# Attended values moved by DMA into the layout of the MLP, denominators applied behind them, and V multiplied ahead of the transposes in two steps of three

## The diff under test

The product with V is still copied out, by ScalarE, into `OT`. SyncE's queue then moves its two halves by DMA to the rows of their head in a layout with channels on partitions, for two heads a tile (`move`). The row sums of a head are turned by one transpose (`turn_sums`), VectorE makes denominators and their inverse on 6x128, and a DMA writes them to HBM and another reads them back, spread over 64 partitions (`rden_to_rows`, `rden_to_all`). GpSimd adds the halves, multiplies by the inverse and splits into high and low part for batch 0 (`complete`); for batch 1 the result is copied into `Xlate`, and split by ScalarE and VectorE as before, now out of SBUF. `turn`, `scale_o`, `sum_halves` and `x_transposes` are gone. The copy of Q's high part (`Q2`) is made by a DMA (`repeat_q`) and no longer by GpSimd. In the steps whose number isn't a multiple of three, TensorE multiplies by V ahead of the transposes. At the end of attention the first tile of the MLP is multiplied ahead of the last product with V. At the start, SyncE's queue issues its loads in another order, and ScalarE's queue writes the bit rows of head 0; the rows of GpSimd's clearing are cleared by VectorE. Five pieces of the weights (before: two) are split behind the attention.

```diff
@@ SyncE @@
+            def repeat_q(hh):
+                s = hh % 2
+                sp.wait_ge(head_split, PARTS * hh + 1)
+                if hh >= 2:
+                    sp.wait_ge(scores_ready, SCORES_START + T * (hh - 1))
+                sp.dma_start(f32(Q2[s][0:D, :]), f32(Qs[s][0:D, :])).then_inc(q2_in[s], 16)
+            def move(hh, m):
+                p, side, cols = hh // 2, slice(hh % 2 * D, (hh % 2 + 1) * D), slice(m * C, (m + 1) * C)
+                sp.wait_ge(o_copied, 2 * hh + m + 1)
...
+                sp.dma_start(main_part(p)[side, cols], OT[m][0:D, :]).then_inc(moved[m], 16)
+                sp.dma_start(lesser_part(p)[side, cols], OT[m][D:P, :]).then_inc(moved[m], 16)
+            def rden_to_rows(hh):
+                sp.wait_ge(rden_done, hh + 2)
+                sp.dma_start(rden_rows[hh, :].rearrange("(t p) -> t p", t=T), rden[:, :]).then_inc(rden_out, 16)
+            def rden_to_all(hh):
+                p, side = hh // 2, slice(hh % 2 * D, (hh % 2 + 1) * D)
+                sp.wait_ge(rden_out, 16 * (hh + 2))
...
+                sp.dma_start(Rden[p % 2][side, :], rden_rows[hh:hh + 1, :].to_broadcast([D, S])).then_inc(rden_in[p % 2], 16)
+            def during(h):
+                if h > 0:
+                    move(h - 1, 0)
+                    rden_to_rows(h - 1)
+                    move(h - 1, 1)
+                    rden_to_all(h - 1)
+                if h + 3 < HEADS:
+                    load_qk(h + 3)
+                if h + 2 < HEADS:
+                    spread_rows(h + 2)
+                    repeat_q(h + 2)
+                    sp.wait_ge(head_split, PARTS * (h + 1))
+                    load_v(h + 2, h % 2)
+                if h + 3 < HEADS:
+                    sp.wait_ge(head_split, PARTS * (h + 1) + 4)
+                    load_head(h + 3, (h + 1) % 2)
@@ the start of SyncE's queue @@
-            load_both(qk_raw, 0, qk_in)
             sp.wait_ge(planes_clear, 1)
             for a in range(4):
...
+            load_both(qk_raw, 0, qk_in)
             load_head(0, 0)
+            load_both(Pe[1], 1, qk1_in)
+            sp.wait_ge(rows_clear, 4)
             sp.dma_start(cst[:, :], consts[:, 0:P]).then_inc(consts_in, 16)
-            load_both(Pe[1], 1, qk1_in)
+            load_head(1, 1)
+            spread_rows(1)
+            load_qk(2)
             load_v(0, 0)
+            repeat_q(1)
...
-            sp.wait_ge(hash_mm, 1)
-            load_both(qk_raw, 2, qk_in)
-            sp.wait_ge(rows_clear, 4)
-            for s in range(2):
-                spread_rows(s, s)
@@ GpSimd @@
+            def complete(p):
+                big, small = main_part(p), lesser_part(p)
+                for m in range(2):
+                    pool.wait_ge(moved[m], 16 + 64 * (p + 1))
+                nc.gpsimd.tensor_tensor(small[:, :], small[:, :], big[:, :], ALU.add).then_inc(x_added, 1)
...
+                if p < KD:
+                    nc.gpsimd.tensor_tensor(small[:, :], small[:, :], Rden[p % 2][:, :], ALU.mult).then_inc(x_scaled, 1)
...
+                    hi_of(XTh[0][:, p, :], small[:, :], xt_high)
+                    lo_of(XTl[0][:, p, :], small[:, :], XTh[0][:, p, :], x_done)
@@ TensorE: steps @@
                     if n + 2 < TILES or not last:
                         pe.wait_ge(exp_done, g0 + n + 1)
                         scores((n + 2) % TILES, pair + (n + 2) // TILES)
+                    if last and n >= 3 * HC:
+                        if n < TILES - 1:
+                            times_v(pair, 2, range(HC * (n % HC), HC * (n % HC) + HC))
+                    elif n >= HC and n % HC:
+                        times_v(pair, n // HC - 1, range(2 * (n % HC), 2 * (n % HC) + 2))
                     transposes(g0 + n, n)
+                    if n % T == 1 and n > T:
+                        if hashed:
+                            pe.wait_ge(bits_made, hh0 + n // T + 2)
+                        turn_sums(hh0 + n // T - 1, (n // T - 1) % 2)
                     if first:
                         if n == 0:
                             pe.wait_ge(qk_in, 64)
                             pe.wait_ge(bits_made, 2)
-                            hash_planes(qk_raw, MISC)
+                            hash_planes(qk_raw)
...
-                        turn(cc0 + n // HC - 2)
...
-                    elif n >= HC:
-                        times_v(g0, hh0, n // HC - 1, range(2 * (n % HC), 2 * (n % HC) + 2))
+                    if n >= HC and n % HC == 0 and not (last and n >= 3 * HC):
+                        times_v(pair, n // HC - 1, range(2))
@@ TensorE: the end of attention, and the start @@
             def finish():
-                turn(cc - 2)
+                turn_sums(HEADS - 1, 1)
+                v_tile(0, 0)
                 last_times_v()
-                pe.wait_ge(x_done, START + 2 * HB)
-                for t in range(HC):
-                    x_transposes(0, t)
-                turn(cc - 1)
...
-            hash_planes(qk_raw, MISC)
-            warm(4)
+            hash_planes(qk_raw)
+            warm(24)
+            scores(0, 0)
             pe.wait_ge(bits_made, 1)
             pe.wait_ge(qk1_in, 32)
-            hash_planes(Pe[1], MISC)
-            warm(4)
-            scores(0, 0)
+            hash_planes(Pe[1])
             scores(1, 0)
@@ VectorE: steps @@
                     pt_lo(g0 + n, n)
+                    if n % T == 2 and n > T:
+                        denominators(hh0 + n // T - 1)
+                    if n % T == 3 and n > T:
+                        inverse(hh0 + n // T - 1)
@@ VectorE: the start @@
+            maximum(0, 0, first=True)
             make_bits(1, 1)
-            maximum(0, 0, first=True)
```

More of the change, by code:

```diff
@@ L99, in bucket_attention_mlp_kernel, with put_xt @@
         w_raw = [put(f"w_raw{s}", [P, 1024], F32) for s in range(2)]
-        X = put("X", [P, B, T, DM], F32)
-        Y = X
+        base_x = cursor[0]
+        Y = put("Y", [P, B, T, DM], F32)
+        end_x = cursor[0]
+        XTh, XTl, Gh, Gl, Vh, Vf, Vl = ([] for _ in range(7))
+        def put_xt(b):
+            XTh.append(put(f"XTh{b}", [P, KD, S], F32R))
+            XTl.append(put(f"XTl{b}", [P, KD, S], F32R))
+        cursor[0] = base_x
+        put_xt(0)
+        assert cursor[0] <= end_x
+        cursor[0] = end_x
+        row = S * 4
+        Xun = []
+        for half, rows in ((0, (T - 2, T - 1)), (1, (T - 2, T - 1))):
+            for k in rows:
+                cursor[0] = base_wsp + (half * T + k) * row
+                Xun.append(put(f"Xun{len(Xun)}", [P, S], F32))
+        lesser = list(Xun)
+        for half in range(2):
+            cursor[0] = base_wsp + (half * T + T - 3) * row
+            lesser.append(put(f"lesser{half}", [P, S], F32))
+        main = []
+        for k in range(KD):
+            cursor[0] = base_x + k * row
+            main.append(put(f"main{k}", [P, S], F32))
+        main += Xun
+        cursor[0] = end_x
         base_late = cursor[0]
@@ L139, in bucket_attention_mlp_kernel @@
         PTl = [put(f"PTl{s}", [P, T, C], F32R) for s in range(2)]
+        OT = [put(f"OT{s}", [P, C], F32) for s in range(2)]
+        Rden.append(put("Rden1", [P, S], F32))
+        den_part, den, rden, den_eps = (put(n, [T, P], F32) for n in ("den_part", "den", "rden", "den_eps"))
         end_b = cursor[0]
-        XTh, XTl, Gh, Gl, Vh, Vf, Vl = ([] for _ in range(7))
         for b in range(2):
@@ L252, in bucket_attention_mlp_kernel @@
         row_in = [sem(f"row_in{s}") for s in range(2)]
+        q2_in = [sem(f"q2_in{s}") for s in range(2)]
+        moved = [sem(f"moved{m}") for m in range(2)]
+        sums_turned = sem("sums_turned")
+        rden_out = sem("rden_out")
+        rden_in = [sem(f"rden_in{s}") for s in range(2)]
+        x_added, x_scaled = sem("x_added"), sem("x_scaled")
+        xt_high = sem("xt_high")
+        late_in = sem("late_in")
         scores_ready = sem("scores_ready")
@@ L327, in _ @@
         def _(sp):
-            for start in (pt_split, o_scaled, den_done, x_done, added, h_lo, w2_done):
+            for start in (pt_split, x_done, added, h_lo, w2_done):
                 sp.sem_inc(start, START)
-            sp.sem_inc(av_done, AV_START)
+            sp.sem_inc(rden_done, 1)
+            for start in (rden_out, *moved):
+                sp.sem_inc(start, 16)
             sp.sem_inc(scores_ready, SCORES_START)
@@ L556, in _ @@
                 split_qk(hh, s, first=hh == 0)
[L557 to L564, removed]
+                if hh == 1:
                     for n in range(2):
                         load_piece(n)
[L567 to L572, removed]
+                elif hh % 2:
+                    split_piece((hh - 3) // 2)
+                elif hh >= 4:
+                    complete((hh - 4) // 2)
+                split_v(hh, s)
+            for p in range(NP - 2, NP):
+                complete(p)
+            for n in range(NP - 1, PIECES):
+                if n == KD + T - 2:
```

(48 more changed lines are left out.)

286 lines of the change are left out of this document (128 added, 158 removed).

## The program it belongs to

```python
q_bucket = bits of (q @ proj > 0);  k_bucket = bits of (k @ proj > 0)      # 6 planes
mask = q_bucket[:, :, :, None] == k_bucket[:, :, None, :]
scores = np.where(mask, scale * q @ k.T, -1e9)
attn = np.exp(scores - max(scores));  attn = attn / (sum(attn) + 1e-09)
x = (attn @ v) laid out as [batch, token, head * 64 + channel]             # 2 x 768 x 512
h = np.maximum(x @ w_in, 0);  u, v = halves of h
v_n = (v - mean(v)) / sqrt(var(v) + 1e-06)
y = (u * (w_spatial @ v_n + b_spatial)) @ w_out
yn = (y - mean(y)) / sqrt(var(y) + 1e-06) * g_ln
out = y + np.maximum(yn @ w_ch1, 0.0) @ w_ch2
```

## The kernel as it stood

| what | value |
|---|---|
| time, median of 3 runs | 701.48 us (701.22 to 701.56) |
| the profiled execution | 702.44 us |
| its span in the trace | 700.6 us |
| granted TensorE clock, mean | 0.981 |
| TensorE multiplies busy | 660.5 us (94%) |
| VectorE, ScalarE, GpSimd busy | 469.8, 347.5, 349.0 us |
| chain that ended last | 80% TensorE, 9% VectorE, 7% issue |
| DMA `qk_raw<-qqT`, issue to landing | 3.2 us |
| DMA `q_raw<-qqT` and `v_raw<-v`, issue to landing | 3.4 and 2.4 us |
| DMA `out<-X`, issue to landing | 2.0 us |

### Profiler output for the unedited kernel

How to read it: one execution, slowest core, us unless ns; L and a number is a source line. 1 busy time by engine, 2 the same in 40 slices (tenths; PEclk the granted TensorE clock), 3 DMA queues, 4 the chain that set the end, 5 groups by cost and what they waited for, 6 DMA issues and landing times.

```text
span 700.6 us, 12268 instructions
## 1 busy us (share of the span) xinstructions
PE 660.5 (94%) x3696; PEld 586.4 (84%) x3696; DVE 469.8 (67%) x941; ACT 347.5 (50%) x775; POOL 349.0 (50%) x336
## 2 busy tenths in 40 slices
PE   4699999999999999999999998899999989999997
PEld 1587888888788898999889997798999779989996
DVE  2589888888888894525556488665556897555634
ACT  1488888888888895421344243422223423332210
POOL 6578877777665514000002035475558755666630
PEclk7699999999999999999999999999999999999999
DMA  7433343444223100100000011031111113112102
GB/s 209 141 118 108 117 146 110 123 124 130 84 86 118 37 0 24 61 1 1 0 1 1 1 60 61 1 120 61 60 60 61 60 76 136 62 60 74 46 1 90
DMA packets 20757, 49.57 MB, mean 71 GB/s; under 512 B 3952, under 2 KB 7664, under 8 KB 20720
## 3 DMA queue, kind: packets, MB, share of 16 engines
q1 hardware_dynamic: 19376, 43.60, 19.0%
q0 software_dynamic: 1344, 5.51, 2.5%
HBM read 44.77 MB, written 3.15 MB: 68 GB/s over the span
## 4 chain that ended last, share of the span: by engine, by line
PE 80%; DVE 9%; issue 7%; SPq 2%; ACT 1%; DMA 1%; DVEq 0%; ACTq 0%
PE bank L595 19%; PE bank L597 18%; PE bank L596 18%; PE bank L631 7%; PE bank L613 4%; PE bank L643 3%; PE bank L614 3%; PE bank L645 3%; DVE negated L1173 2%; DVE PTl L1188 2%; PE bank L654 2%; PE bank L620 1%; DVE den L1203 1%; DVE BL L1303 1%; DMA KL<-bits 1%
## 5 line engine op out<-in xcount | busy, mean ns | idle before, releaser
L1173 DVE TENSOR_SCALAR_CACHE_REDUCE negated<-bank 128x768 bf16<-128x768 f32 x96 | 91.3, 951 | 39.9 <-PE bank L614 38.7
L947 ACT ACTIVATE PTh<-bank 128x384 fp32r<-128x384 f32 x192 | 85.9, 491 | 32.6 <-PE bank L631 32.2
L1188 DVE SCALAR_TENSOR_TENSOR PTl<-bank,PTh 128x384 fp32r<-128x384 f32 x192 | 97.4, 547 | 1.8 <-ACT PTh L947 1.7
L631 PE MATMUL bank<-cst,Pe 128*128 128x128 f32 x576 | 85.3, 280 | 12.0 <-DVE PTl L1188 12.0
L952 ACT ACTIVATE Pe<-bank,neg_max 128x768 f32<-128x768 f32 x96 | 86.9, 905 | 15.6 <-DVE negated L1173 15.0
L631 PEld LDWEIGHTS bank<-cst,Pe 128*128 128x128 f32 x576 | 65.7, 141 | 29.0 <-DVE PTl L1188 18.9
L595 PE MATMUL bank<-BH,W1H 128*128 128x384 f32 x224 | 77.4, 346 | 7.6 <-DVE U4s L1334 3.5
L595 PE MATMUL bank<-W2H,Hh 128*128 128x512 f32 x192 | 76.0, 396 | 1.3 <-DVE Hl L1340 1.0
L597 PE MATMUL bank<-BH,W1L 128*128 128x384 f32 x224 | 76.5, 341 | 0.0
L596 PE MATMUL bank<-BL,W1H 128*128 128x384 f32 x224 | 76.2, 340 | 0.0
L596 PE MATMUL bank<-W2L,Hh 128*128 128x512 f32 x192 | 75.8, 395 | 0.0
(11 more groups left out here) (148 smaller groups left out, 1586.7 us busy)
## 6 DMA issues: line engine op xcount, KB each, us to landing
w_pair<-w_ch SPq DMA_DIRECT2D x16, 1024.0 KB, 4.8
q_raw<-qqT SPq DMA_DIRECT2D x16, 384.0 KB, 3.4
k_raw<-kkT SPq DMA_DIRECT2D x16, 384.0 KB, 4.1
v_raw<-v SPq DMA_DIRECT2D x16, 192.0 KB, 2.4
out<-X SPq DMA_DIRECT2D x12, 256.0 KB, 2.0
qk_raw<-qqT SPq DMA_DIRECT2D x15, 192.0 KB, 3.2
qk_raw<-kkT SPq DMA_DIRECT2D x15, 192.0 KB, 3.1
w_raw<-w_spT POOLq DMA_DIRECT2D x6, 384.0 KB, 3.6
```

Source lines behind the costliest of these rows:

```text
L631: last = nc.tensor.transpose(bank[:, PT_BANK + j, r * P:(r + 1) * P], Pe[n % 2][:, k * P:(k + 1) * P], ident)
L947: nc.scalar.activation(dst, src, ACT.Copy).then_inc(done, 1)
L1173: nc.vector.tensor_scalar(halves(negated[:, :]), bank[:, 2 * (n % 2):2 * (n % 2) + 2, 0:C], -SCALE, NO_MATCH, ALU.mult, ALU.min, accum_out ...
L1188: nc.vector.scalar_tensor_tensor(out=PTl[m][part], in0=bank[:, PT_BANK + j, 0:C].rearrange("p (k q) -> p k q", k=HC), scalar=EVERY_KEY, in ...
```

## Expected

TensorE was taken to bound the kernel where the change acts. Terms: 701.5 - 9 (heads) - 4 (end of attention) - 5 (`x_transposes`) + 2 (start) = 685.5 us, range 674 to 696, faster 0.90.

## Measured

New time over old: 1.030, so slower.

The changed kernel takes 723.93 us (715.76 to 725.5, 4 runs) and the kernel before 701.35 us: a ratio of 1.030, 95% interval 1.022 to 1.038. It is 22.6 us slower. The profiled execution took 725.5 us, its span is 723.7 us.

A forecast was written before the change was run, and what follows sets the result against it.

The forecast's parts named there:

- the term for SyncE's queue: Attention: about 13 us of issues and landings behind a head's inverse, against about 11.5 us; a stall of some 0.8 us.
- multiplying by V first would remove waits: Steady attention: most of TensorE's 10.7 us of waits for the low part should go, 0.75 us a head.
- the price of the start: Kernel start: hash rows of head 2, issued behind head 1's bit rows, land near 31.5 us; a loss of 2 us.
- a window of 11.5 us: Attention: the time the next head's scores have for SyncE's queue to get through its chain, about 11.5 us.
- TensorE's 14.1 us: Attention: what TensorE alone would allow per head, with the new transpose of the sums and some waits left.
- the 14.7 us forecast: Attention: time taken for a head with the queue's stall included, from 15.34 us before.
- a gain of 9: Attention: about 9 us gained over 14 heads at 14.7 us a head.
- The end of attention gains 4 us: End of attention: the first MLP tile fills TensorE's waits and the `turn`s are gone, about 4 us gained.
- the missing transposes of X 5 us: Behind attention: the other nine to ten `x_transposes` are gone, 5 us gained.
- On the other side: the chain grows to over 16 us, 709 us.: Slower case: slower landings add 0.8 us a head and 5 us at the start, 709 us; slower had chance 0.07.

The follow-up runs named there:

- the queue reordered: Kernel with late read back, V behind, new start, splits held: SyncE issues moves and hash rows, bit rows and Q, inverse write, V and heads, read back last; 680.62 us.

## Looking back

### Why the prediction was wrong

Forecast were 685.5 us, 16 us less than before; measured were 723.9 us, 22.6 us more. TensorE's work did shrink: with the feeding repaired a steady head takes 14.4 us, for 15.3 before. What failed first is the term for SyncE's queue, put at a stall of 0.8 us a head; with it two more: that multiplying by V first would remove waits, and the price of the start. (A head is done in six steps of 128 queries; a bit row is one of the small DMAs that carry the bucket bits to the rows of the scores.)

**The main cause is the serial chain on SyncE's queue.** The changed kernel puts, in one in-order queue, the write of the inverse denominators, a wait for its landing, its read back, and behind these the hash rows, eight bit rows and the copy of Q that TensorE needs to begin a later head. With the read back alone issued behind the copy of Q, and nothing else changed, the kernel took 699.5 us (ratio 0.9995 to the kernel before, where the change had 1.030), and TensorE's wait of 15.1 us for `Q` between 60 and 250 us was gone. So that wait and that read, in that place, are worth 21 us by the ratios and 24 us by the times, the whole net loss. The queue stood 28.2 us for the landing in that stretch; the read's own issue takes 0.47 us a head. That it is the wait and not the read is read from the trace; no run moved the one without the other. What still parts those 699.5 us from the forecast of 685.5 is in the other terms below.

**Step by step:**

- *"The queue's chain is some 13 us and leaves a stall of 0.8 us a head."* The mechanism was right, the term mis-sized. In the head whose chain was read out it takes 16.6 us, from the end of the inverse at 157.64 us to the landing of Q at 174.21. I had priced both landings by other, quicker ones: 2.0 us for a write of 3 KB, measured 2.91 here and up to 6.2 us in another head; 2.4 us for the copy of Q, measured 5.15 us from its issue in this chain (2.7 in the median). These two differences make the whole 3.6 us. TensorE then waited 3.67 us for this head. The sum was also worked out wrongly: 13 us against a window of 11.5 us leaves 1.5 us and not 0.8, which on top of TensorE's 14.1 us is 15.6 us a head, a small loss, and about 698 us in place of 685.5. So the forecast's own terms didn't promise a gain in attention. In this head the window was in truth 12.9 us. A head takes 16.38 us instead of the 14.7 us forecast (15.33 before), which makes a loss of 14 us over 13 heads out of a gain of 9. The two heads behind them lose another 7 us, by the same queue: TensorE waits 4.7 us for Q there, and with the read back issued late they take as long as before, within 1 us.

- *"V ahead of the transposes removes most of TensorE's 10.7 us of waits."* Wrong in sign. In the kernel before, this order alone made the time 710.6 us, 10 us more: TensorE's waits for the low part grew from 10.7 to 14.8 us. Two waits a head of about 0.4 and 0.3 us became one of 1.0 to 1.1 us, and it stands in a step where V stays behind the transposes. My reading, which no run isolates, is that TensorE reaches the transposes later, so that the low part which the next ones need comes later by as much. A wait of an engine isn't won by giving it other work first when that work delays what the wait is for. Nor was the order needed for the gain: with V behind and the queue reordered, TensorE's waits for the low part were 3.0 us between 60 and 250 us, where they had been 10.0 before the change. In the changed kernel, undoing the order gave about 6 us, though the two intervals overlap. With the read back issued late it gave 2, and with the whole queue reordered none (680.6 and 680.4 us).

- *"The start loses 2 us."* Right in mechanism, too small. The load of the hash rows of head 2 stands behind eight bit rows, lands at 34.4 us where 31.5 was forecast, and TensorE waits 7.1 us. V of head 0 stands behind the same rows, which holds up GpSimd's split of head 1. Head 1 begins 7.5 us later than before. With both loads moved ahead of the rows, the kernel with the read back late and V behind took 7 us less (691.3 for 698.3). With the hash rows alone moved, in the changed kernel, nothing was gained: TensorE then waited 4.9 us for the split of head 1.

- *"The end of attention gains 4 us, the missing transposes of X 5 us."* The first gained 2.5 us (the changed kernel is behind by 28.2 us at the last maximum, by 25.7 at the second V tile). The second gained 2.6 us net. Of it, 5.5 us came behind the first multiply by `WspH`, the start of the mixing over the tokens, and 2.9 us were lost ahead of it, by a cost that I had put at nothing: the splits of five weight pieces, of which two had been left before, now run beside VectorE's normalisation of V. Three normalisations took 2.0 to 2.6 us each and not 0.54 us. Moving two splits there in the kernel before, without any other change, cost 5 us (705.0); holding them back in the kernel with the read back late, V behind and the start repaired gave 6 us (691.3 to 684.8).

- *"On the other side: the chain grows to over 16 us, 709 us."* That was the right rival, with 0.07 for its side. It had the chain to within 0.6 us and still fell 15 us short, since it left out the last two heads (7 us), took the full 9 us of gains at the end (5 came), and had 2 to 3 us too little each for the heads and the start. Its price was partly luck: by the window of 11.5 us a chain of 16 us stalls every head by 4.5 us, not by 0.8. Measured were 1.05 us a head in the mean, and they weren't even: from head 4 to head 8 every second head stalled by some 3.5 us and the ones between not at all.

**What the change is worth:** with the queue reordered, V behind, the start repaired and the splits held back, it takes 680.6 us, 2.9% less than before (2.6 to 3.2%). A head is down to 14.4 us in the steady part, for which I had taken 14.1 us as TensorE's own limit; TensorE is busy 98% of the time there. The gain forecast was there, and was given back in feeding.

**What stays open:** why V first costs 10 us in the kernel before. With two thirds of ScalarE's scaling left out it still costs 6 us, with VectorE's denominators out of the way 8.5 us. In the repaired kernel it costs nothing. With the reciprocal left out there too, the two orders differ by 3.9 us, so a common limit may hide a part; which limit, no run shows.

### What to carry to other kernels

When a change moves work from engines to DMA, write down the in-order queue as if it were an engine: every issue with its 0.3 to 0.8 us, every wait for a landing, and what the next block of work needs from behind it; then order it by deadline, and put waits for landings last. Price a landing by the slowest row of a busy stretch, not by an idle one. And see which operations of GpSimd slide into a new neighbourhood of VectorE when other work is taken away ahead of them.

### What the runs showed of the hardware that I had not expected

**VectorE beside GpSimd.** In the changed kernel a normalisation of 128x512 took 0.54 us alone and up to 2.61 us beside GpSimd's splits. The three slow ones (1.96, 2.61 and 2.60 us) each began behind the start of a split and ended 0.3 us behind its end. Denominators of 128x3 with two operands in SBUF took 0.16 us in the median and up to 1.54 us in the kernel before; getting them off the path there (behind the low part) made that kernel 0.85% faster, 695.0 us, with no work removed. The Trainium skill, "SBUF — State Buffer", section "Who interferes with whom", says that an instruction of VectorE in a two-port mode and one of GpSimd exclude each other: whichever is issued first keeps the shared ports for its whole length, and the other blocks fully. It also says that an instruction of VectorE with two inputs in SBUF contends with one of GpSimd that reads SBUF. The traces agree in the waiting, by the 0.3 us above; whether the normalisation runs in a two-port mode, no run here shows.

**TensorE's clock behind a stall.** In the changed kernel the granted clock fell behind some long waits. Columns: stretch, its length, busy us (x instructions) of TensorE, its weight loads, VectorE, ScalarE, GpSimd; granted clock, DMA share, GB/s.

```profile
203.00:207.00 4.00, 1.89 (x12) 1.38 (x12) 3.80 (x9) 2.94 (x7) 0.00 (x0) 1.00 0.86 221
207.00:212.00 5.00, 5.00 (x22) 4.91 (x23) 2.34 (x6) 1.87 (x4) 2.82 (x4) 0.66 0.81 219
```

TensorE was busy 1.89 of 4 us, and then worked for 3.4 us at 1.2 instead of 2.4 GHz (multiplies of 128x384 at 0.53 for 0.33 us). From 22 to 40 us the mean is 0.59, where the kernel before had 0.80. The 3.4 us are an estimate from the mean of 0.66 over 5 us; at half the clock they cost some 1.7 us more. So a stall can cost more than its length. Not every stall does: between 102 and 112 us TensorE was busy 6.97 of 10 us, and the clock stayed at 1.00 there and behind it.

**A reciprocal of 6x128 takes 0.93 us**, one of 128x3 takes 0.16 us. A head needs one of the first or two of the second, so fewer partitions with more elements in each made the inverse of a head some 0.6 us longer.

```profile
L1279 DVE RECIPROCAL rden<-den x16: 929/929/942, 58.4 to 296.9; 6x128 f32<-6x128 f32 x16
```

**A small DMA's landing.** The write of 3 KB of inverses to HBM took 2.6 to 4.4 us on the chain that ended last in attention. The longest lay beside that chain. Timeline of SyncE's queue: the write, and the read back that waits for it, 6.2 us later.

```profile
172.78 0.30 SPq L435 DMA_DIRECT2D rden_rows<-rden  x1
...
179.00 0.47 SPq L443 DMA_DIRECT2D Rden<-rden_rows  x1
```

The Trainium skill, "DMA: Bandwidth & Descriptors", section "Anatomy of one DMA — SWDGE (gpsimd) path", gives about 2.0 us as the fixed part of one DMA, for those that GpSimd issues. This one is SyncE's, and it takes more. By the page's figure, as an estimate, the chain of the head shown would have been 0.9 us shorter (2.0 for 2.91 us). The DMA engines were busy 0.55 of the time between 66 and 210 us, where they had been busy 0.36 of it before; that the load is the reason isn't shown by itself.
